# The second layer of each expert block in two column tiles of 64 tokens, one of them fed from a copy of w2

**Trace summary.** The page is one execution under the profiler, slowest core; times in us unless marked ns, Lnnn a source line. Parts: engine busy times, 40 slices in busy tenths (PEclk is TensorE's granted clock), DMA queues, the critical chain, the costliest instruction groups (busy, mean ns, idle before and its releaser), DMA issues.

```text
span 539.2 us, 10012 instructions
## 1 busy us (share of the span) xinstructions
PE 519.7 (96%) x3523; PEld 409.6 (76%) x3524; DVE 175.8 (33%) x461; ACT 140.7 (26%) x313; POOL 100.6 (19%) x133
## 2 busy tenths in 40 slices
PE   8999989799999979999999999999997999999997
PEld 7899979688878868878888788887874565665655
DVE  4566666310100100010101001010032766667663
ACT  3778731011211111111112111121111232332341
POOL 3476610210100100010101101010202113213100
PEclk9999998899999997999999999999999999999999
DMA  5999709859964894455463554636502111211101
GB/s 137 283 294 284 219 25 337 298 185 358 322 214 154 294 365 141 152 170 195 129 225 133 197 167 149 215 122 218 183 13 64 34 37 49 61 36 49 38 12 36
DMA packets 43207, 88.92 MB, mean 165 GB/s; under 512 B 4909, under 2 KB 24525, under 8 KB 43181
## 3 DMA queue, kind: packets, MB, share of 16 engines
q1 hardware_dynamic: 35318, 74.35, 42.1%
q0 software_dynamic: 2640, 9.01, 5.2%
q10 hardware_dynamic: 5222, 5.20, 3.1%
HBM read 77.52 MB, written 11.03 MB: 164 GB/s over the span
## 4 chain that ended last, share of the span: by engine, by line
PE 90%; DVE 3%; SPq 2%; DMA 2%; issue 2%; ACT 0%; POOL 0%; DVEq 0%; ACTq 0%; POOLq 0%
PE ps_y L1196 22%; PE ps_a L1183 21%; PE ps_y L1247 10%; PE ps_a L1179 6%; PE ps_y L1094 4%; PE ps_a L1237 4%; PE ps_lr L1237 3%; PE ps_t L1160 2%; PE ps_a L1051 2%; PE ps_b L1000 2%; DMA w_now<-w 2%; PE ps_b L1061 2%; PE ps_b L1256 2%; PE ps_lr L1103 1%; SPq L321 1%
## 5 line engine op out<-in xcount | busy, mean ns | idle before, releaser
L1196 PE MATMUL ps_y<-w_sb,hiddenT 128*128 x496 | 138.7, 433 | 0.7 <-ACT y_sb L617 0.7
L1183 PE MATMUL ps_a<-xT,w_now 128*128 128x128 f32 x992 | 122.2, 283 | 0.0
L1183 PEld LDWEIGHTS ps_a<-xT,w_now 128*128 128x128 f32 x992 | 116.3, 196 | 3.9 <-issue 0.4
L1196 PEld LDWEIGHTS ps_y<-w_sb,hiddenT 128*128 128x128 f32 x496 | 91.9, 190 | 35.4 <-issue 1.2
L886 DVE COPY xT<-ps_t 64x128 f32<-64x128 f32 x86 | 24.2, 282 | 280.3 <-PE ps_t L1160 279.7
L492 POOL DMA_INDIRECT xg<-x_dram,token_idx x31 | 29.5, 952 | 268.0 <-PE ps_t L1160 246.5
L608 ACT ACTIVATE hiddenT<-ps_a 128x512 f32<-128x512 f32 x62 | 37.0, 597 | 141.6 <-PE ps_a L1183 141.6
L1247 PE MATMUL ps_y<-wout_sb,hT 128*128 128x320 f32 x192 | 53.8, 434 | 0.9 <-DVE hT L945 0.9
L1247 PEld LDWEIGHTS ps_y<-wout_sb,hT 128*128 128x128 f32 x192 | 35.7, 190 | 15.0 <-issue 1.1
L617 ACT COPY y_sb<-ps_y 128x320 f32<-128x320 f32 x31 | 13.2, 425 | 129.7 <-PE ps_y L1196 129.7
L1179 PEld LDWEIGHTS ps_a<-xT,w_now 64*128 64x128 f32 x496 | 31.8, 196 | 18.9 <-issue 18.9
(11 more groups left out here) (195 smaller groups left out, 489.1 us busy)
## 6 DMA issues: line engine op xcount, KB each, us to landing
w_now<-w SPq DMA_DIRECT2D x31, 1024.0 KB
w_sb<-w SPq DMA_DIRECT2D x8, 1280.0 KB, 11.1
w_now<-w SPq DMA_DIRECT2D x62, 128.0 KB
y_dram<-y_sb ACTq DMA_DIRECT2D x31, 160.0 KB, 2.3
mb_sb<-m_dram SPq DMA_DIRECT2D x9, 512.0 KB, 7.0
kvo_sb<-kvo SPq DMA_DIRECT2D x12, 324.0 KB
qk_sb<-qk SPq DMA_DIRECT2D x24, 160.0 KB
gate_o<-og SPq DMA_DIRECT2D x12, 160.0 KB, 6.4
```

The lines of the kernel that those rows point to most:

```text
L1183: last = pe.matmul(ps_a[:, f // 4, (f % 4) * P:(f % 4 + 1) * P], w1_now[:, u, k * F + f * P:k * F + (f + 1) * P], xT[:, k], start=False, s ...
L1196: last = pe.matmul(ps_y[:, 0:DM], hiddenT[:, u, k], w.rearrange("p o n -> p (o n)"), start=(k == 0), stop=(k == FT - 1))
```

**Starting point.**

| what | value |
|---|---|
| median of 3 runs | 540.91 us (540.62 to 541.95) |
| the profiled execution, its own time | 541.33 us |
| its span in the trace | 539.2 us |
| TensorE matmuls busy | 519.7 us, 96% |
| TensorE weight loads busy (overlap the matmuls) | 409.6 us, 76% |
| VectorE busy | 175.8 us, 33% |
| ScalarE busy | 140.7 us, 26% |
| GpSimd busy | 100.6 us, 19% |
| share of TensorE in the chain that ended last | 90% |

**Reference program.**

```
N, D, E, F = 1536, 320, 8, 1024
top2 = the two experts of each token, by noisy logits
for e in range(E):
    for k in range(2):
        mask = top2[:, k] == e
        h = np.maximum(x[mask] @ w1[e], 0.0)          # first layer, 320 -> 1024
        out[mask] += top2_w[mask, k, None] * (h @ w2[e])   # second layer, 1024 -> 320
```

**Patch.** The 128 tokens of a block's second layer are split. Tokens 0 to 63 use columns 0 to 63 of the array and write PSUM partitions 0 to 63; tokens 64 to 127 use columns 64 to 127 and write partitions 64 to 127. Both stream the 320 columns of w2. The first tile reads w2 where it was; the second reads it from w2_low, a new buffer of one expert's w2 (128 partitions by 2560 float32) that VectorE fills for every block, after the second layer of the block before is done.

```diff
+        w2_low = place("w2_low", [P, FT, DM])
...
-            with dve.Fori(0, NBLK) as i:
+            def copy_w2(b):
+                dve.wait_ge(b_y, done(b - 1))
+                ex = dve.value_load(block_expert[0:1, ds(b, 1)], min_val=0, max_val=E - 1)
+                dve.tensor_copy(w2_low[:].rearrange("p k n -> p (k n)"),
+                                w2_sb[:, ds(ex, 1)].rearrange("p o k n -> p (o k n)")).then_inc(w2_copied, 1)
+
+            copy_xT(0, b_turned, b_xT)
+            for b in range(1, E + 1):
+                copy_xT(b, b_turned, b_xT)
+                dve.wait_ge(w2_in[b - 1], 16)
+                copy_w2(b - 1)
+            with dve.Fori(E + 1, NBLK) as i:
                 copy_xT(i, b_turned, b_xT)
+                copy_w2(i - 1)
+            copy_w2(NBLK - 1)
...
             def second_layer(b, u):
                 e = expert_of(b)
                 pe.wait_ge(b_ysb, done(b - 1))
+                pe.wait_ge(w2_copied, b + 1)
                 for k in range(FT):
                     if k % 4 == 0:
                         pe.wait_ge(b_relu, 2 * b + k // 4 + 1 + R)
                     w = w2_sb[:, ds(e, 1), k]
-                    last = pe.matmul(ps_y[:, 0:DM], hiddenT[:, u, k], w.rearrange("p o n -> p (o n)"),
+                    pe.matmul(ps_y[0:64, 0:DM], hiddenT[:, u, k, 0:64], w.rearrange("p o n -> p (o n)"),
+                              start=(k == 0), stop=(k == FT - 1))
+                    last = pe.matmul(ps_y[64:128, 0:DM], hiddenT[:, u, k, 64:128], w2_low[:, k],
                                      start=(k == 0), stop=(k == FT - 1))
                 last.then_inc(b_y, 1)
```

More of the change, by code:

```diff
@@ L260, in build @@
         b_ysb = sem("b_ysb")
+        w2_copied = sem("w2_copied")
         y_out = [sem(f"y_out{u}") for u in range(2)]
```

**Effect.** Run time went up by 1.0%.

| what | before | after |
|---|---|---|
| median | 541.43 us (540.62 to 542.48, 6 runs) | 546.93 us (545.80 to 548.34, 6 runs) |
| ratio to before | 1 | 1.0103, 95% interval 1.0084 to 1.0123 |
| profiled execution, its own time | 541.33 us | 547.82 us |
| span of the trace | 539.2 us | 545.7 us |
| TensorE matmuls busy | 519.7 us | 523.2 us |

What follows compares the result with a forecast made beforehand. The prediction took TensorE to bound the kernel where the change acts, and summed 540.9 + 8.6 (loop) + 2.5 (last block's exposed copy) = 552 us. Range: 8 times in 10 between 541 and 568 us; faster 0.12, same 0.08, slower 0.80.

Steps and rivals of the forecast that it cites:

- TensorE bounds the kernel, and tiles overlap, so the work in passes stays the same: Second layer: 32 records instead of 16, each 320 columns over half the array's width; same column passes if two tiles stream at once.
- One pass is lost per group, as the tiles start one after the other: 0.28 us per block, 8.6 us: Second layer of each block: 17 passes of 276 ns instead of 16, 0.28 us more, 8.6 us over 31 blocks.
- 276 ns for each pass: Second layer before the change: 4.41 us for 16 records, taken as 276 ns each.
- The copy is hidden in the loop: VectorE's w2 copy may run from 252.60 to 257.69, 5.1 us; it would take at most 4.2 us, an upper estimate.
- Exposed once, before the last block, 2 to 4 us: Before the last block two second layers follow each other, so the copy is exposed there once, some 2 to 4 us.
- The other side: the streams cover each other's gaps and 31 blocks gain 5 us: Second layer: overlap shortens passes by some 10 ns, lag hidden; about 5 us gained, about 538 us; faster given 0.12.

**Why the prediction was right in direction and twice too high in its main term.**

The prediction added two terms to 540.9 us, 8.6 us for the loop and 2.5 us for the last block, and gave 552 us; the kernel went from 541.43 to 546.93 us. The main cause of the slowdown is one more change of TensorE's array layout per block, from the full array to column tiles, which cost 0.15 us in each of 31 blocks. With the tiles alone, the second tile reading a fixed expert's w2 without any copy or wait, the kernel took 543.71 us against 540.53 us (ratio 1.0061). With the changed kernel less its last copy it took 544.22 us against 540.93 us (1.0060). The second cause is that last copy, for which TensorE waits. That the direction came right owes something to luck: the loss that the prediction expected in the loop is not there, and the one that came was no term of it.

- **"TensorE bounds the kernel, and tiles overlap, so the work in passes stays the same": right.** Two tiles of 496 records were busy for 140.1 us each, where 496 records of full width had been busy for 138.7 us. Each pass came 0.27 us behind the one before it, before and after. The tiles of a pair started 5 to 12 ns apart in the trace. The Trainium skill, page "TensorE: Matmul & The Clock Gate", Part 3, says that matmuls at different tile positions run concurrently in the same array, at an issue overhead of about 4 ns per tile. This trace agrees that they run together, with the few ns more of its own starts.
- **"One pass is lost per group, as the tiles start one after the other: 0.28 us per block, 8.6 us": the wrong mechanism, and twice the size.** No pass is lost. The block went from 9.50 to 9.65 us: 0.10 us ahead of the first tiled pass, whose weight load comes after 0.20 us without a load where the kernel before had no such gap, and 0.05 us in the first spacing (0.32 us, not 0.27). With full-width passes in the first half of each second layer and column tiles in the second half, the loss moved to the border in the middle, where no wait for the copy stands, and a block took 9.65 us again; putting seven switches into each second layer made a block 1.20 us longer and the kernel take 575.33 us. The prediction read the lag from the first layer's row tiles: their 1.09 us is 0.19 us more than eight pairs at 112 ns. In the trace of the kernel before the second tile of each pair starts 6 to 8 ns behind the first, and the 0.19 us lies at the two borders, in a first spacing of 0.21 us and in 0.21 us from the last pair to the first full-width pass, where the others are 0.11 us. Carried over as a fixed time and not as a pass of the longer kind, the same 0.19 us would have given 5.9 us over 31 blocks. The Trainium skill, page "TensorEngine Tiling (Array Packing)", Key Properties, states the rule without a price: "Changing tiling mode (not just tile) drains the TensorE". These traces agree that a change costs time, 0.14 us into column tiles and 0.20 us back from them to the full array; whether the array was empty in between they do not show.
- **"276 ns for each pass": not the pass.** The 4.41 us that the prediction divided by 16 held the switch into the row tiles of the next first layer, 0.36 us behind the last pass start. The passes themselves were 0.27 us apart. That same switch is why leaving the column tiles cost nothing new: 0.37 us after against 0.36 us before. Only the entry was added.
- **"The copy is hidden in the loop": right in the loop's rows.** It took 1.49 us, not the upper estimate of 4.2, and ended 2.8 us before it was needed. With the copy and full tiles the block took 9.49 us, as before. The kernel with copies for all blocks but the last took 1.2 us more (0.3 to 2.2) than the kernel before, and no row of the loop accounts for it; some 0.5 us of it lies outside the traced span.
- **"Exposed once, before the last block, 2 to 4 us": right, at its lower end.** TensorE waited 2.47 us there instead of 0.70 us; the stretch from the last first layer to the third stage grew by 1.97 us. Without this one copy the ratio fell from 1.0103 to 1.0060, some 2.3 us.
- **"The other side: the streams cover each other's gaps and 31 blocks gain 5 us": no.** The supposed gaps were the misread 276 ns. The weight loads became shorter (137 ns instead of 190), but they had lain under the passes already.
- **Not foreseen: a little was given back.** Once, near 200 us, the first layer waits for its w1: 3.12 us before, 4.04 us after. From 200 to 215 us, that wait and what follows it, the granted clock averaged 0.77 before and 0.89 after. The two blocks there took together 25.14 us before and 24.99 us after, which is 6.1 and 5.7 us over two ordinary blocks. With seven switches in each second layer the blocks of 10.69 us showed no such wait, and this loss was absent.

The sum by rows: 29 x 0.148 = 4.3 us, less 0.5 us at that place, plus 1.97 us at the end and 0.7 us ahead of the second block is the 6.5 us between the two spans. The medians differ by 5.5 us; the profiled execution of the changed kernel, 547.82 us, lay above its median.

The parts measured alone do not add up as they stand: tiles without the copy cost 3.2 us, the copy with full-width passes 4.5 us, and both together 5.5 us. The granted clock differed: 0.990 to 0.994 in the executions with tiles alone and 0.984 in those with the copy alone, against 0.987 on the mean before. By the spans of the kernel before, 1.8 us longer at 0.984 than at 0.990, this is worth about 1.1 us in favour of the tiles and 1.0 us against the copy, as an estimate; and 0.9 us of the copy's cost lay outside the traced span. That leaves about 4.3 us for the tiles, near the 4.6 us of 31 blocks at 0.15 us, and 2.6 us for the copy, of which 1.6 us shows at the last block. Why the clock differed between these kernels, beyond the one wait near 200 us, was not tested.

What was not tried: an order of the groups with fewer changes of layout.

**What to carry to other kernels.**

Splitting a matmul that already fills the array into column tiles gained nothing here: the pairs run together, but each pass still streams as many columns. Count the borders between groups of different tile layout in a loop; here each new one cost 0.14 to 0.20 us, and a border that was there already was not paid twice (0.37 us from column tiles to row tiles, 0.36 us from the full array to them). A copy with room to spare in the loop can still be exposed where the loop's order ends, as here at the last block. And where two parts of a change are measured alone, compare their granted clocks before their times are added.

**What the runs showed of the hardware.**

Tiles of 64 columns with 320 moving float32 columns run side by side with no visible loss from two streams: 0.27 us per pair of passes, as for one full-width pass. Going back from column tiles to the full array cost 0.20 us, more than the 0.14 us into them: the first two full passes behind the border lay 0.38 us apart, where the first two tiled ones lay 0.32 us apart. A full-width weight load overlaps the passes of the group before it as long as the layout stays; with seven switches in each second layer the trace shows 0.44 us without a load at each border into column tiles and 0.49 us at each border back, and behind the short turning group the changed kernel shows 0.20 us.
